# Fused pooled attention, soft MoE and squared ReLU on one core: the turns of pair 0's values a unit later, with smaller pooling parts, later phi loads and more identity products

## The chip, the cores and the metric

The kernel runs on one core of one Trainium2 chip. The metric is the device time in microseconds (us) of one execution. Three executions of the kernel before were timed, and their median stands for it. One more execution was taken by the hardware profiler; all views below are of that one.

## What is computed

Three stages follow each other, all in fp32 (batch 8, 8 heads, 576 positions, head width 64). The reference, cut to what matters:

```python
# 1: attention against keys and values that are means over 8 neighbours (72 keys of a head)
k_p = k.reshape(B, H, Sp, pool, D).mean(axis=3)
v_p = v.reshape(B, H, Sp, pool, D).mean(axis=3)
scores = scale * np.matmul(q, k_p.transpose(0, 1, 3, 2))
scores = scores - np.max(scores, axis=-1, keepdims=True)
attn = np.exp(scores)
attn = attn / (np.sum(attn, axis=-1, keepdims=True) + 1e-09)
x = np.matmul(attn, v_p)                      # as rows: [4608, 512]
# 2: soft mixture of 8 experts with 4 slots each
logits = x @ phi
slot_input = softmax_over_tokens(logits).T @ x
slot_out = relu(slot_input @ w1[e]) @ w2[e]   # for each expert e
x = softmax_over_slots(logits) @ slot_out
# 3: squared ReLU
r = np.maximum(x @ w_in, 0.0)
out = (s * (r * r) + b) @ w_out
```

Only the first 40 us or so of stage 1 are touched by the change.

## The kernel before

**Pairs and units.** The batches go in pairs (4 pairs), and a pair has 9 units (TPP) of 128 by 8 query rows, so there are 36 units U. Unit 4 of a pair (MIXED) holds queries of both batches. Each engine has its own stream of instructions, written out in Python as a loop over steps n, and the streams meet only through semaphores. In step n, unit n has its queries turned (TensorE, line 1748) and kept (ScalarE, 874), unit n - 1 has its scores made (TensorE, 1722, or 1715 for a mixed unit), their maximum taken (VectorE, 1188) and subtracted (1234), unit n - 2 has its exponentials (ScalarE, 945), their sum (VectorE, 1227) and reciprocal (1238) and the multiplication by it (GpSimd, `normalise`, 821), unit n - 3 has its weights turned (TensorE, 1769), and unit n - 4 has its logits made (TensorE, 1628). The subtraction reads the scores out of PSUM, and the scores of the next unit wait for it. An instruction that waits holds everything behind it on its engine.

**Keys and values of a pair.** Each comes in three pieces u of 768 KB. A piece is loaded into one of three buffers (`kvbuf`; `load_kv`, line 672), summed over 8 neighbours, turned on TensorE (`turn_keys`, `turn_values`, 1540) and kept by ScalarE (881, 890). The pieces take the buffers in turn, in the order keys of pair 0, values of pair 0, keys of pair 1, values of pair 1 and so on; piece number c is loaded once piece c - 3 has been summed. So the load of values piece 0 of pair 1 waits until keys piece 0 of pair 1 is summed.

**Who sums.** VectorE sums some pieces in three groups g of about 1 us (1134 for keys, 1155 for values piece 0 of pair 1) and makes the second copy in one more instruction (1138, 1158); values piece 1 of pair 0 it sums in one instruction of three groups (1145, `pool_values`). GpSimd sums the others with `halve` (801) and `pool_rest` (808 and twice 814). The tables in `dve_keys` and `pool_parts` say in which step n each part stands, for pairs 1, 2 and 3; `dve_values` puts the three groups of values piece 0 of pair 1 into steps 5, 6 and 7.

**Values of pair 0.** `value_step` puts their turns at steps 1, 2 and 3. After them, in step 4 (`weights_step`), TensorE multiplies the turned values with phi (`values_phi`, 1563); ScalarE keeps that product, and the logits of unit 0 need it.

**Start.** SyncE issues the loads in the order keys of pair 0, queries (1 MB), phi (two loads), values of pair 0, the mixed queries, the other queries, keys of pair 1. TensorE fills its waits at the start with products of the identity that nothing reads: WARM = 20 ahead of the first keys and START_WARM = 7 behind them (1595).

## Time and profile before

| | |
|---|---|
| three timed executions | 647.83, 650.93 (median), 653.58 us |
| profiled execution, its own time | 647.89 us |
| span of the profiled execution | 646.1 us |
| TensorE busy (PE) | 624.8 us, 97% |
| VectorE busy (DVE) | 481.6 us, 75% |
| ScalarE busy (ACT) | 448.8 us, 69% |
| GpSimd busy (POOL) | 124.8 us, 19% |
| mean granted TensorE clock | 0.993 of full |

The span is the stretch from the first to the last recorded instruction; the execution's own time is 1.8 us longer. TensorE's share is high over the whole program, but it is an average: in the first 40 us the engines wait for each other and for loads, and the granted clock dips there. A row of the timeline gives start, length, engine, line, operation, what is written and read, how many instructions are merged, and in brackets how long the engine was idle before and what ended that idleness. A matrix product in fp32 is recorded as two instructions on TensorE.

### The profile page before, as it was taken

The numbers are of one execution on the slowest core, as the hardware profiler recorded it, in microseconds if no ns is written. First come the engines' busy times: TensorE is split into PE (matmuls) and PEld (weight loads), VectorE is DVE, ScalarE is ACT, GpSimd is POOL, SyncE is SP. The second block draws the span as 40 slices with busy tenths as digits, with TensorE's granted clock in tenths as the row PEclk, the third lists the DMA queues.
The fourth block names the chain that finished last, engine by engine and source line by source line (L and its number), as shares of the span: only waits on it lengthen the run. The fifth ranks groups of instructions, "written<-read, shape, count | busy, mean of one in ns | idle before, by whom it ended". The sixth has DMA issues, their size and how long they took to land.

```text
span 646.1 us, 16685 instructions
## 1 busy us (share of the span) xinstructions
PE 624.8 (97%) x6462; PEld 544.3 (84%) x6462; DVE 481.6 (75%) x796; ACT 448.8 (69%) x754; POOL 124.8 (19%) x126
## 2 busy tenths in 40 slices
PE   7799999999999999999999999999999999999996
PEld 6676777776754348889999999999999999999996
DVE  5888685665446658896788788887888887888876
ACT  2587777777422279996777777777777777777772
POOL 4787897622210020004000000000000000000001
PEclk9799999999999999999999999999999999999999
DMA  9978979683649970001000000000000000000001
GB/s 337 319 222 328 321 240 408 181 323 142 261 164 428 412 299 1 1 1 61 18 23 31 21 16 32 16 32 16 32 16 32 16 32 16 16 32 16 33 18 66
DMA packets 26005, 80.50 MB, mean 125 GB/s; under 512 B 6496, under 2 KB 14688, under 8 KB 23392
## 3 DMA queue, kind: packets, MB, share of 16 engines
q1 hardware_dynamic: 25952, 79.76, 33.1%
q8 instruction: 37, 0.61, 0.4%
q14 instruction: 16, 0.13, 0.1%
HBM read 70.32 MB, written 9.44 MB: 123 GB/s over the span
## 4 chain that ended last, share of the span: by engine, by line
PE 85%; DMA 4%; POOL 4%; DVE 3%; issue 2%; ACT 1%; SPq 0%; DVEq 0%; ACTq 0%; POOLq 0%
PE bank L1996 17%; PE bank L2007 17%; PE bank L1997 17%; PE bank L1901 5%; PE bank L1769 4%; PE bank L1748 2%; PE bank L1628 2%; PE bank L1722 2%; DMA early<-in_moe_w_out_dram 2%; PE bank L1924 2%; PE bank L1927 2%; PE bank L1931 2%; PE bank L1837 2%; PE bank L1861 2%; DMA kvbuf<-in_v_dram 2%
## 5 line engine op out<-in xcount | busy, mean ns | idle before, releaser
L1385 DVE TENSOR_TENSOR lo_sb<-a_sb,hi_sb 128x896 fp32r<-128x896 f32 x128 | 140.1, 1094 | 56.9 <-PE bank L2007 55.5
L1050 ACT ACTIVATE hi_sb<-a_sb 128x896 fp32r<-128x896 f32 x128 | 122.2, 955 | 77.2 <-PE bank L1997 74.7
L1997 PE MATMUL bank<-w_lo,hi_sb 128*128 128x256 f32 x381 | 96.9, 283 | 0.0
L1996 PE MATMUL bank<-w_hi,hi_sb 128*128 128x256 f32 x381 | 96.9, 283 | 0.0
L1035 ACT ACTIVATE a_sb<-r_sb 128x512 f32<-128x512 f32 x144 | 91.1, 632 | 6.4
L2007 PE MATMUL bank<-w_hi,lo_sb 128*128 128x256 f32 x381 | 87.1, 283 | 0.0
L1028 ACT ACTIVATE r_sb<-bank 128x512 f32<-128x512 f32 x144 | 83.7, 581 | 0.0
L1996 PEld LDWEIGHTS bank<-w_hi,hi_sb 128*128 128x128 f32 x381 | 73.1, 192 | 0.0
L1997 PEld LDWEIGHTS bank<-w_lo,hi_sb 128*128 128x128 f32 x381 | 73.1, 192 | 0.0
L861 POOL TENSOR_TENSOR pu_sb<-pu_sb,logits 128x256 f32<-128x256 f32 x1 | 0.7, 742 | 334.5 <-DVE x_sb L1443 334.5
L1996 PE MATMUL bank<-t_early,hi_sb 128*128 128x256 f32 x256 | 64.2, 283 | 0.0
L1997 PE MATMUL bank<-t_early,hi_sb 128*128 128x256 f32 x256 | 64.2, 283 | 0.0
L2007 PEld LDWEIGHTS bank<-w_hi,lo_sb 128*128 128x128 f32 x381 | 64.0, 192 | 0.0
L1996 PE MATMUL bank<-t_late,hi_sb 128*128 128x256 f32 x252 | 63.2, 283 | 0.0
L1997 PE MATMUL bank<-t_late,hi_sb 128*128 128x256 f32 x252 | 63.2, 283 | 0.0
L969 ACT ACTIVATE aT<-bank 72x512 f32<-72x512 f32 x72 | 38.9, 589 | 19.9 <-PE bank L1769 19.9
L1901 PE MATMUL bank<-cT,g_st 128*128 (+1 forms) x256 | 51.5, 283 | 0.0
L821 POOL TENSOR_TENSOR ex<-ex,den 128x576 f32<-128x576 f32 x36 | 41.4, 1150 | 48.6 <-DVE den L1238 48.6
L1188 DVE TENSOR_REDUCE mx<-bank 128x8 f32<-128x576 f32 x36 | 27.2, 756 | 29.7 <-PE bank L1722 22.5
L1996 PEld LDWEIGHTS bank<-t_early,hi_sb 128*128 128x128 f32 x256 | 49.1, 192 | 0.2
L1997 PEld LDWEIGHTS bank<-t_early,hi_sb 128*128 128x128 f32 x256 | 49.1, 192 | 0.0
L1996 PEld LDWEIGHTS bank<-t_late,hi_sb 128*128 128x128 f32 x252 | 48.4, 192 | 0.0
(213 smaller groups left out, 1324.9 us busy)
## 6 DMA issues: line engine op xcount, KB each, us to landing
early_third<-in_moe_w_dram SPq DMA_DIRECT2D x5, 2048.0 KB, 12.1
kvbuf<-in_k_dram SPq DMA_DIRECT2D x12, 768.0 KB, 5.7
kvbuf<-in_v_dram SPq DMA_DIRECT2D x12, 768.0 KB, 6.0
out_dram<-o_sb SPq DMA_DIRECT2D x36, 256.0 KB, 2.3
qbuf<-in_q_dram SPq DMA_DIRECT2D x8, 1024.0 KB, 8.1
early<-in_moe_w_dram SPq DMA_DIRECT2D x4, 2048.0 KB, 10.7
late<-in_moe_w_dram SPq DMA_DIRECT2D x3, 2048.0 KB, 14.7
after_last<-in_moe_w_dram SPq DMA_DIRECT2D x2, 2048.0 KB, 8.2
```

What stands on the lines that cost most here:

```text
L821: pool.tensor_tensor(e, e, r, ALU.mult).then_inc(a_ready, 1)
L969: act.activation(aT[:, HB * g:HB * (g + 1), :], bank[A_B[g]][0:KEYS, :].rearrange("p (a g) -> p a g", a=HB), ACT.Copy).then_inc(aT_kept, 1)
L1028: act.activation(r_sb[:, n % 2, :], h_bank[:, :], ACT.Relu).then_inc(r_ready, 1)
L1035: act.activation(a_sb[:, n % ARING, 0:CH], r_sb[:, n % 2, :], ACT.Square).then_inc(g_ready, 1)
L1050: act.activation(hi_sb[:, n % 2, :], a_sb[:, n % ARING, P:2 * CH], ACT.Copy).then_inc(hi_ready, 1)
L1188: dve.reduce_max(m, scores, AX.X).then_inc(mx_ready, 1)
L1385: dve.tensor_tensor(lo_sb[:, n % 2, :], a_sb[:, n % ARING, P:2 * CH], hi_sb[:, n % 2, :].bitcast(F32), ALU.subtract).then_inc(lo_ready, 1)
L1769: last = pe.transpose(bank[A_B[g]][0:KEYS, P * a:P * (a + 1)], ex[:, ex_slot(U), HB * g + a, 0:KEYS], ident[:, :])
L1901: last = pe.matmul(bank[7][:, PAIR * i:PAIR * (i + 1)], g_st[:, P * f:P * (f + 1)], cT[:, bass.ds(c * PAIR + CH, PAIR)], start=True, stop= ...
L1996: pe.matmul(acc, hi, rhs_hi, start=(k == 0 and (at == AT1 or at % 2 == 1)), stop=False, skip_group_check=True)
L1997: last = pe.matmul(acc, hi, rhs_lo, start=False, stop=False, skip_group_check=True)
L2007: last = pe.matmul(half_bank(odd, at), lo_sb[:, n % 2, P * lhs:P * (lhs + 1)], rhs_hi, start=False, stop=(k == KP - 1), skip_group_check=True)
```

## The change

The numbers that set the order:

```diff
-    START_WARM = 7
+    START_WARM = (9, 3, 3, 4, 2, 3)
...
         def value_step(i, u):
-            return TPP * i - 1 + u if i else u + 1
+            return TPP * i - 1 + u if i else (2, 3, 3)[u]
...
         def value_bank(i, u):
-            return bank[Q_B]
+            return bank[MISC if (i, u) == (0, PIECES - 1) else Q_B]
...
-                steps = ((3, 4, 4), (10, 11, 11), tuple(TPP * PAIRS - 19 + g for g in range(GP)))[i - 1]
+                steps = ((4, 4, 5), (10, 11, 11), tuple(TPP * PAIRS - 19 + g for g in range(GP)))[i - 1]
...
-                steps = ((3, 4, 4, 5, 6, 7, 7, 8), (10, 11, 12, 12, 13, 14, 15, 16, 17, 17),
+                steps = ((4, 4, 5, 5, 6, 7, 7, 8), (10, 11, 12, 12, 13, 14, 15, 16, 17, 17),
```

SyncE (the phi loads), GpSimd (`normalise(0)` between the halves of the last piece) and ScalarE (the second piece of the keys is kept ahead of the first queries):

```diff
             load_q(0, 0)
+            for u in range(PIECES):
+                load_kv(1, 0, u)
             sp.wait_ge(phi_zero, 1)
...
-            for u in range(PIECES):
-                load_kv(1, 0, u)
             load_q(0, 2)
...
-            for which, u in ((0, 1), (1, 0), (1, 2)):
+            for which, u in ((0, 1), (1, 0)):
                 halve(which, 0, u)
                 pool_rest(which, 0, u)
+            halve(1, 0, 2)
+            normalise(0)
+            pool_rest(1, 0, 2)
...
             keep_keys(0, 0)
+            keep_keys(0, 1)
```

VectorE sums values piece 1 of pair 0 in three groups, two in step 1 and one in step 2, and copies once:

```diff
-            def pool_values(u):
+            def pool_values(u, g):
...
-                groups = vp[:, GP * u:GP * (u + 1)]
-                dve.reduce_sum(groups[:, :, 0, :], kvbuf[:, slot].rearrange("p g (r d) -> p g d r", r=POOL),
-                               AX.X).then_inc(v_pooled_dve, 1)
-                dve.wait_ge(v_pooled_dve, 1)
-                dve.reduce_sum(groups[:, :, 1, :], groups[:, :, 0, :].unsqueeze(3), AX.X).then_inc(v_pooled_dve, 1)
+                dve.reduce_sum(vp[:, GP * u + g, 0, :], kv_groups(slot, g), AX.X).then_inc(v_pooled_dve, 1)
+                if g == GP - 1:
+                    groups = vp[:, GP * u:GP * (u + 1)]
+                    dve.wait_ge(v_pooled_dve, GP)
+                    dve.tensor_copy(groups[:, :, 1, :], groups[:, :, 0, :]).then_inc(v_pooled_dve, 1)
...
-                if n == 1:
-                    pool_values(1)
+                for g in ((), (0, 1), (2,))[n] if n < GP else ():
+                    pool_values(1, g)
```

TensorE:

```diff
             turn_keys(0, 0, 0)
-            for _ in range(START_WARM):
-                pe.matmul(bank[A_B[0]][:, 0:P], ident[:, :], ident[:, :], start=True, stop=True)
+            fill_start(START_WARM[0])
+            turn_keys(0, 1, 0)
+            fill_start(START_WARM[1])
...
                 if n == 0:
-                    turn_keys(0, 1, 0)
                     turn_keys(0, 2, 0)
+                if n < GP:
+                    fill_start(START_WARM[2 + n])
...
                     turn_values(i, u, n)
+                if n == 2:
+                    fill_start(START_WARM[5])
```

How the rows move on each engine, at the places that matter. On TensorE, from the first keys to the weights of unit 0 (kp, qbuf, vp: summed keys, queries, summed values; ex: the attention weights; ident x7 and the like: identity products). Before:

```order
L1540 MATMUL bank<-ident,kp 128x128 x3
L1595 MATMUL bank<-ident 128x128 x7
L1748 MATMUL bank<-ident,qbuf 128x128 x4
L1540 MATMUL bank<-ident,kp 128x128 x6
L1722 MATMUL bank_2<-k_sb,qT 64x72 x16
L1748 MATMUL bank<-ident,qbuf 128x128 x4
L1540 MATMUL bank<-ident,vp 128x128 x3
L1722 MATMUL bank_2<-k_sb,qT 64x72 x16
L1748 MATMUL bank<-ident,qbuf 128x128 x4
L1540 MATMUL bank<-ident,vp 128x128 x3
```

In the changed kernel, on the same engine, the line numbers 3 to 8 higher:

```order
L1756 MATMUL bank<-ident,qbuf 128x128 x4
L1543 MATMUL bank<-ident,kp 128x128 x3
L1598 MATMUL bank<-ident 128x128 x3
L1730 MATMUL bank_2<-k_sb,qT 64x72 x16
L1756 MATMUL bank<-ident,qbuf 128x128 x4
L1598 MATMUL bank<-ident 128x128 x4
L1730 MATMUL bank_2<-k_sb,qT 64x72 x16
L1756 MATMUL bank<-ident,qbuf 128x128 x4
L1598 MATMUL bank<-ident 128x128 x2
L1543 MATMUL bank<-ident,vp 128x128 x3
L1598 MATMUL bank<-ident 128x128 x3
L1730 MATMUL bank_2<-k_sb,qT 64x72 x16
```

The scores of unit 1 now stand ahead of the first turn of values; ahead of these rows stand keys x3, identity products x9, keys x3 and identity products x3. The other two turns of values come in one (x6) behind the weights of unit 0.

On VectorE, steps 4 and 5, with what each row waits for (kp: keys of pair 1 being summed; vp: values of pair 1; kv_in0: the load of the first buffer). Before, without the waits:

```order
L1134 TENSOR_REDUCE kp<-kvbuf 128x64 x2
L1138 TENSOR_REDUCE kp<-kp 128x3x64
L1188 TENSOR_REDUCE mx<-bank_2 128x8
L1227 TENSOR_REDUCE den<-ex 128x8
L1234 TENSOR_TENSOR ex<-bank_2,mx 128x8x72
L1238 RECIPROCAL den<-den 128x8
L1155 TENSOR_REDUCE vp<-kvbuf 128x64
L1179 COPY logits<-bank 128x64
```

In the changed kernel:

```order
L1137 TENSOR_REDUCE kp<-kvbuf 128x64 [waits kT_ready,kv_in0] x2
L1191 TENSOR_REDUCE mx<-bank_2 128x8 [waits s_ready,sx_ready]
L1230 TENSOR_REDUCE den<-ex 128x8 [waits a_ready,e_ready]
L1237 TENSOR_TENSOR ex<-bank_2,mx 128x8x72 [waits mx_ready]
L1241 RECIPROCAL den<-den 128x8 [waits sum_ready]
L1137 TENSOR_REDUCE kp<-kvbuf 128x64 [waits kT_ready,kv_in0]
L1141 TENSOR_REDUCE kp<-kp 128x3x64 [waits k_pooled]
L1158 TENSOR_REDUCE vp<-kvbuf 128x64 [waits vT_ready,kv_in0]
L1182 COPY logits<-bank 128x64 [waits lg_ready]
```

The last group of the keys and the row that completes them moved behind the reciprocal of unit 3; the first group of the values of pair 1, which is loaded into the same buffer, now comes directly behind them.

## Rows read from the trace of the kernel before

**Rows 1.** Windows: busy us (count) of PE, PEld, DVE, ACT, POOL; clock, DMA share, GB/s.
```profile
20.00:40.00 20.00, 17.73 (x257) 13.88 (x260) 15.25 (x27) 14.04 (x29) 14.76 (x17) 0.84 0.77 279
40.00:60.00 20.00, 19.11 (x371) 14.76 (x367) 17.60 (x35) 16.09 (x34) 17.15 (x16) 1.00 0.83 272
...
282.00:646.00 364.00, 358.79 (x2964) 357.35 (x2962) 293.80 (x433) 269.25 (x398) 9.66 (x8) 1.00 0.07 26
```

**Rows 2.** Timeline of TensorE, from the first fill to the scores of unit 6.
```profile
8.85 1.73 PE L1595 MATMUL bank<-ident 128*128 128x128 f32 x14
...
12.13 0.66 PE L1748 MATMUL bank<-ident,qbuf 128*128 128x128 f32 x4 [1.55 <-DMA qbuf<-in_q_dram]
...
14.33 0.73 PE L1722 MATMUL bank<-k_sb,qT 64*64 64x72 f32 x32 [0.89 <-ACT k_sb L881]
...
18.41 0.55 PE L1540 MATMUL bank<-ident,vp 128*128 128x128 f32 x3 [2.77 <-POOL vp L814]
...
18.89 0.73 PE L1722 MATMUL bank<-k_sb,qT 64*64 64x72 f32 x32
...
24.56 1.91 PE L1769 MATMUL bank<-ident,ex 128*72 128x128 f32 x8
...
26.27 0.62 PE L1540 MATMUL bank<-ident,vp 128*128 128x128 f32 x3
...
32.59 0.73 PE L1715 MATMUL bank<-k_sb,qT 64*64 64x72 f32 x32
...
37.91 1.07 PE L1769 MATMUL bank<-ident,ex 128*72 128x128 f32 x8
...
39.84 0.73 PE L1722 MATMUL bank<-k_sb,qT 64*64 64x72 f32 x32 [0.55 <-DVE ex L1234]
```

**Rows 3.** Timeline of VectorE, steps 1 and 4 to 6.
```profile
15.12 0.76 DVE L1188 TENSOR_REDUCE mx<-bank 128x8 f32<-128x576 f32 x1 [2.36 <-PE bank L1722]
...
16.58 2.80 DVE L1145 TENSOR_REDUCE vp<-kvbuf 128x192 f32<-128x1536 f32 x1
...
29.86 1.97 DVE L1134 TENSOR_REDUCE kp<-kvbuf 128x64 f32<-128x512 f32 x2
...
31.86 0.35 DVE L1138 TENSOR_REDUCE kp<-kp 128x192 f32<-128x192 f32 x1
...
33.46 0.76 DVE L1188 TENSOR_REDUCE mx<-bank 128x8 f32<-128x576 f32 x1 [1.24 <-PE bank L1715]
...
35.47 0.19 DVE L1238 RECIPROCAL den<-den 128x8 f32<-128x8 f32 x1
...
36.51 1.06 DVE L1155 TENSOR_REDUCE vp<-kvbuf 128x64 f32<-128x512 f32 x1 [0.85 <-DMA kvbuf<-in_v_dram]
...
37.62 0.74 DVE L1188 TENSOR_REDUCE mx<-bank 128x8 f32<-128x576 f32 x1
...
39.62 0.18 DVE L1238 RECIPROCAL den<-den 128x8 f32<-128x8 f32 x1
```

**Rows 4.** Timeline of GpSimd: end of keys piece 1, values piece 0, `normalise(4)`.
```profile
9.97 1.14 POOL L814 TENSOR_TENSOR kp<-kvbuf 128x192 f32<-128x192 f32 x2
...
14.25 1.81 POOL L801 TENSOR_TENSOR kvbuf<-kvbuf 128x768 f32<-128x768 f32 x1 [3.14 <-DMA kvbuf<-in_v_dram]
...
16.14 0.99 POOL L808 TENSOR_TENSOR kvbuf<-kvbuf 128x384 f32<-128x384 f32 x1
...
17.21 1.14 POOL L814 TENSOR_TENSOR vp<-kvbuf 128x192 f32<-128x192 f32 x2
...
39.89 1.15 POOL L821 TENSOR_TENSOR ex<-ex,den 128x576 f32<-128x576 f32 x1 [0.82 <-DVE den L1238]
```

**Rows 5.** Timeline of SyncE's queue: the two phi loads.
```profile
2.76 3.56 SPq L700 DMA_DIRECT2D phi_bd<-in_moe_phi_dram  x2
```

**Rows 6.** The chain that ended last: the loads of values piece 0, pairs 0 and 1.
```profile
8.44 5.75 DMA kvbuf<-in_v_dram
...
32.24 4.24 DMA kvbuf<-in_v_dram
```

More of the change, by code:

```diff
@@ L533, in values_pooled @@
             if values_by_dve(i, u):
-                return v_pooled_dve, (GP + 3 if i else 2)
+                return v_pooled_dve, (2 * (GP + 1) if i else GP + 1)
             return v_pooled, 2 * (PIECES * i + u - (1 if i else 0)) if i else u + 2
@@ L821, in normalise @@
                 pool.tensor_tensor(e, e, r, ALU.mult).then_inc(a_ready, 1)
-            for which, u in ((0, 1), (1, 0), (1, 2)):
+            for which, u in ((0, 1), (1, 0)):
                 halve(which, 0, u)
                 pool_rest(which, 0, u)
+            halve(1, 0, 2)
+            normalise(0)
+            pool_rest(1, 0, 2)
             for n in range(STEPS):
-                if 0 <= n - 2 < UNITS:
+                if 0 < n - 2 < UNITS:
                     normalise(n - 2)
@@ L950, in _ @@
                 if n == 0:
-                    keep_keys(0, 1)
                     keep_keys(0, 2)
@@ L1156, in pool_values_group @@
                 if g == GP - 1:
-                    dve.wait_ge(v_pooled_dve, GP + 2)
+                    dve.wait_ge(v_pooled_dve, 2 * GP + 1)
                     dve.tensor_copy(vp[:, 0:GP, 1, :], vp[:, 0:GP, 0, :]).then_inc(v_pooled_dve, 1)
@@ L1592, in _, with fill_start @@
                 pe.matmul(bank[S_B[0]][:, 0:P], ident[:, :], ident[:, :], start=True, stop=True)
+            def fill_start(times):
+                for _ in range(times):
+                    pe.matmul(bank[A_B[0]][:, 0:P], ident[:, :], ident[:, :], start=True, stop=True)
             turn_keys(0, 0, 0)
-            for _ in range(START_WARM):
-                pe.matmul(bank[A_B[0]][:, 0:P], ident[:, :], ident[:, :], start=True, stop=True)
+            fill_start(START_WARM[0])
+            turn_keys(0, 1, 0)
+            fill_start(START_WARM[1])
             def fold_logits(U):
```

## The prediction

> **What bounds the kernel now.** I read the windows first. From 40 us on TensorE is busy nearly all the time (19.11 of 20 us, later 358.79 of 364) at full clock, while 20 to 40 us shows 17.73 and a mean granted clock of 0.84 [rows 1]. The change touches only the stretch before 40 us. The later stages run off semaphores of this one, so I take what is won or lost by the scores of unit 6 to reach the end one for one.
>
> Then the timelines, engine by engine. TensorE takes its stream in order, and the turn of values piece 0 stands ahead of the scores of unit 1. It waits 2.77 us for GpSimd, which starts summing that piece at 14.25, when its load has landed, and ends at 18.35 [rows 2, 4]. So the scores of unit 1 come at 18.89, 4.56 us after those of unit 0, where a unit later takes about 3.6 us (32.59 to 39.84 for two) [rows 2]. Behind that wait the clock falls to 1.2 GHz: a mean of 0.84 over 20 us is 6.4 us at half [rows 1]. Eight turns of weights take 1.91 us there against 1.07 at full clock [rows 2]. VectorE is the second thing to watch: its row of the keys of pair 1 ends the wait for a buffer, and the chain passes from it through a load of 4.24 us back to VectorE [rows 3, 6].
>
> **The start, up to the scores of unit 4.** One product of fill is two recorded instructions, 14 of them 1.73 us, so 0.25 us each at most [rows 2].
> - *Keys ahead of queries.* Nine products end near 11.0, under the wait for keys piece 1, which GpSimd sums by 11.1 (9.97 + 1.14 [rows 4]). Turn and three products then reach to about 12.2, so the queries are turned at 12.2 instead of 12.13 [rows 2]. ScalarE has one copy of keys less behind the queries, about 0.4 us. The scores of unit 0 come at about 14.0 instead of 14.33. Bounds: 0 and 0.9 us, the wait on that row [rows 2].
> - *Phi behind the values.* The two phi issues hold SyncE for 3.56 us [rows 5]. SyncE now has them after the values. The queries and the values may land some tenths earlier, but the fill already covers 12.13, and the turn of piece 0 waits for the queries of unit 2 (below). I take 0. Bounds: 0.6 us won at most (phi is 64 KB beside 1 MB of queries); the mixed queries are issued 3.6 us later and are wanted only near 25 us, nothing lost.
> - *Values a unit later.* Maximum and subtraction of unit 0 end 1.46 us after they start (15.12 to 16.58) [rows 3], so at 16.3 now, and the scores of unit 1 follow at about 16.4 instead of 18.89. That is the wait removed: 2.5 us there.
> - *What is late next.* VectorE now sums two groups of values piece 1 first, 1.97 us [rows 3], so the maximum of unit 1 starts at 18.25 and its reciprocal of unit 0 at 20.25 (2.0 us from maximum to reciprocal, 37.62 to 39.62 [rows 3]). GpSimd multiplies unit 0 from 20.5 to 21.65, and only then finishes values piece 2: from 808 to the end of 814 is 2.21 us (16.14 to 18.35) [rows 4], so 23.9. The last turn of values comes at 23.95 instead of 26.27 [rows 2]. Cutting the 2.80 us sum in three costs nothing more, three groups being 3.0 and the last copy about as long as before.
> - From that turn on nothing is changed in kind: 6.3 us to the scores of unit 4 (26.27 to 32.59) [rows 2]. These come at 30.3. **Gain so far 2.3 us.** Bounds: 0 if the clock falls as before, 4.0 if the piece-2 chain goes as early as TensorE could take it.
> - *More identity products.* 24 instead of 7. 17 more cost 4.2 us at most, all in waits of TensorE: 12 ahead of the queries, 3 under ScalarE's copies of the keys, 4 under VectorE's first maximum, 2 and 3 beside unit 1. I take 0 and expect the clock to stay full through 20 to 26 us; the gain above has that in it.
>
> **The keys of pair 1, a step later.** This is the largest term, and it is a loss. VectorE's groups stood at steps 3, 4, 4 and now stand at 4, 4, 5. Before, all three and the second copy were done at 32.21, SyncE issued values piece 0 of pair 1 into that buffer at 32.24, and it landed 4.24 us later [rows 3, 6], while VectorE did the maximum, sum, subtraction and reciprocal of step 5 (33.46 to 35.66). It waited 0.85 us for it [rows 3]. Now the third group stands behind that reciprocal, and directly behind it, in the same step, the first group of the values that need the same buffer. Nothing of VectorE's lies between, so the whole load is bare. Counted from the scores of unit 4 (S4):
> - reciprocal ends at S4 + 3.07 (35.66 - 32.59); one group 0.99, second copy with its gap 0.38: load issued at S4 + 4.4;
> - landed at S4 + 8.7; group of values to the maximum of unit 5 takes 1.11 (36.51 to 37.62), so that maximum is at S4 + 9.8, before at S4 + 5.03;
> - the scores of unit 6 follow 2.22 us after it (37.62 to 39.84) [rows 2, 3].
>
> That is +4.75 us. Queued behind the waiting group are the maximum, sum, subtraction and reciprocal of step 6; TensorE waits for them with the scores of unit 6, GpSimd with `normalise(4)`, at 39.89 before [rows 4]. From there GpSimd is busy 17.15 of 20 us [rows 1], so it makes up little. Bounds: the load is never seen below 4.24 nor above 5.75 [rows 6], so between 4.7 and 6.3; below that only if VectorE reaches the third group earlier, and it can't before S4's scores are read. VectorE idles instead at 29.4 to 31.1, where the third group could have stood.
>
> The Trainium skill ("DMA: Bandwidth & Descriptors", section on the anatomy of one DMA) gives a load about 2 us whatever its size plus bytes over 436 GB/s, fitted on GpSimd's path: an estimate of 3.8 us for 768 KB. The row says 4.24. By the page the loss is 0.4 smaller, and no load can be made to fit the gap.
>
> **The clock behind that wait.** TensorE runs out of work: behind the turn of the keys at S4 + 4.4 it has about one unit's work, 3.6 us, so it ends near S4 + 8.0, and the scores of unit 6 come at S4 + 12.0. That is 4 us idle, longer than the 2.77 us behind which the clock fell before [rows 1, 2]. I expect a second fall to 1.2 GHz. At half clock work is about 1.8 times as long (1.91 over 1.07 [rows 2]), so a unit of 3.6 us costs up to 2.9 more. GpSimd's own pace covers part. Bounds 0 and 5.8 (6.4 us as before are two units); I take 1.4, half a unit, since the work lost over 6.4 us at half is 3.2 and some half of it is covered.
>
> The Trainium skill ("TensorE: Matmul & The Clock Gate", part on PE-mode transpose) says transposes don't count as activity as products do. By that rule the attention stage, full of transposes, would not get its clock back soon and the term would near 5.8; the rows show 1.00 in 40 to 60 us, so I give it little.
>
> **Sum.** -2.3 + 4.75 + 1.4 = +3.85 us. The profiled span of 646.1 becomes 650, its own time 647.89 becomes 651.7. That execution was 3.0 us below the median of 650.93, so for the median I say 654.7.
>
> **Rivals.**
> - *Not slower: the wait is covered after all.* If units 5 and 6 have slack that I don't see, or the third group comes into the idle 29.4 to 31.1 through a unit 4 that is later than I think, the 4.75 shrinks below the start's gain. With all of it gone the time is 650.93 - 2.3 = 648.6. It decides from the point where the bare load is under 2.3 us. For it: the start really loses 2.77 us before. Against: the order on VectorE, which nothing can pass. 0.2.
> - *Slower by over 1%: the clock stays low for two units behind the wait.* 4.75 - 2.3 + 5.8 = +8.2, so 659.1; it decides once the fall costs more than 4.1 us. For it: the longer idle time. Against: GpSimd is the slower engine there. 0.15.
> - *The change doesn't do at the start what it says*: the clock falls near 20 us all the same, or values piece 2 is as late as before. Then 0 instead of -2.3: 657.0. 0.1.
> - My forecast, the load bare and the clock costing 0 to 2.8: 0.55.
>
> **The numbers.** Measurements of this kernel tell about 1%, 6.5 us, from no change. Forecast, covered case and lost start lie within it; the low clock case lies above it. Slower by over 1% takes that case and a little of the third (0.17), faster only a start better than its bound (0.03), the rest is within 1%. The range runs from 647.5, the covered case with its spread, to 659.5.
>
> **What would show it.** In the changed kernel: scores of unit 1 at about 16.4 and of unit 4 at about 30.3; a wait of VectorE's first group of pair 1's values on the load of 4 us or more, where 0.85 stood; scores of unit 6 near 42.3 at full clock up to there; a granted clock under 1 between 42 and 50 us instead of 20 to 26. If VectorE waits under 1 us there, the main step is wrong. If the scores of unit 4 come later than 31.5, the start is.

## The result: slower by 1.8%, outside the range

| | median of 6 | lowest to highest | profiled execution | its span | mean clock |
|---|---|---|---|---|---|
| before | 648.28 us | 647.28 to 653.58 | 647.89 us | 646.1 us | 0.993 |
| after | 660.96 us | 659.88 to 663.85 | 660.36 us | 658.6 us | 0.989 |

The changed kernel takes 1.0177 times as long (95% interval 1.0147 to 1.0207). The forecast was 654.7 us. The direction of the sum was right, and its size was a third of what came: +3.85 us forecast, +12.5 us between the two spans.

I call the start of the scores of unit n Sn. These starts, read off the timelines of TensorE, show where the time goes:

| | S1 | S4 | S6 | S7 | S15 | S16 | S17 | S35 |
|---|---|---|---|---|---|---|---|---|
| before | 18.89 | 32.59 | 39.84 | 43.34 | 76.29 | 80.91 | 85.75 | 163.37 |
| after | 16.95 | 33.88 | 46.46 | 51.47 | 83.56 | 89.14 | 98.15 | 175.67 |
| difference | -1.9 | +1.3 | +6.6 | +8.1 | +7.3 | +8.2 | +12.4 | +12.3 |

There are three losses: 3.2 us between S1 and S4, 6.8 between S4 and S7, and some 5 between S15 and S17. The last is in a stretch that the prediction never looked at.

Windows of the changed kernel (beside [rows 1]; the fields are busy us and count of PE, PEld, DVE, ACT, POOL, then clock, DMA share and GB/s):

```profile
20.00:40.00 20.00, 14.27 (x226) 11.13 (x225) 12.86 (x21) 11.37 (x23) 14.12 (x13) 0.91 0.72 229
40.00:60.00 20.00, 17.02 (x261) 12.04 (x259) 14.03 (x27) 11.91 (x24) 14.41 (x15) 0.83 0.66 213
60.00:80.00 20.00, 19.89 (x346) 14.85 (x349) 15.16 (x33) 16.01 (x34) 15.69 (x15) 1.00 0.89 333
80.00:100.00 20.00, 16.22 (x297) 11.11 (x287) 9.52 (x20) 11.08 (x24) 14.71 (x15) 0.91 0.79 243
```

and the kernel before from 80 to 100 us:

```profile
80.00:100.00 20.00, 19.11 (x386) 14.89 (x382) 14.63 (x30) 14.63 (x34) 17.82 (x18) 1.00 0.81 268
```

There is less of the low clock in 20 to 40 us (0.91, where 0.84 stood), and it is new in 40 to 60 us (0.83, where 1.00 stood). Narrower windows of the changed kernel show three stretches at half clock (1.2 GHz), one of them still at the start and two in 40 to 60 us:

```profile
26.40:29.60 3.20, 3.13 (x42) 2.66 (x42) 0.93 (x2) 1.53 (x4) 1.12 (x2) 0.50 0.94 309
40.20:43.40 3.20, 3.20 (x20) 1.85 (x19) 0.25 (x1) 1.17 (x2) 1.97 (x3) 0.50 0.98 392
47.00:50.20 3.20, 3.20 (x31) 1.82 (x24) 3.03 (x6) 1.02 (x3) 2.82 (x3) 0.50 0.42 73
```

From 80 to 100 us comes the surprise: TensorE is busy 16.22 of 20 us, where 19.11 stood, and its clock falls once more (0.50 from 94.8 to 98.0 us).

The start, on TensorE (beside [rows 2]):

```profile
16.95 0.73 PE L1730 MATMUL bank<-k_sb,qT 64*64 64x72 f32 x32 [0.28 <-DVE ex L1237]
...
24.29 1.07 PE L1778 MATMUL bank<-ident,ex 128*72 128x128 f32 x8 [2.09 <-POOL ex L821]
...
26.47 0.90 PE L1543 MATMUL bank<-ident,vp 128*128 128x128 f32 x3 [0.78 <-POOL vp L814]
...
33.88 0.73 PE L1723 MATMUL bank<-k_sb,qT 64*64 64x72 f32 x32
...
46.46 0.95 PE L1730 MATMUL bank<-k_sb,qT 64*64 64x72 f32 x32 [2.57 <-DVE ex L1237]
```

The 2.77 us wait ahead of the scores of unit 1 is gone. A wait of 2.09 us for GpSimd's multiplication of unit 0 has come in its place, and the last turn of values comes at 26.47, where it was at 26.27. GpSimd itself (beside [rows 4]) and SyncE's queue (beside [rows 5]):

```profile
14.65 1.82 POOL L801 TENSOR_TENSOR kvbuf<-kvbuf 128x768 f32<-128x768 f32 x1 [3.06 <-DMA kvbuf<-in_v_dram]
...
21.33 1.81 POOL L801 TENSOR_TENSOR kvbuf<-kvbuf 128x768 f32<-128x768 f32 x1 [2.55 <-DMA kvbuf<-in_v_dram]
...
23.09 1.15 POOL L821 TENSOR_TENSOR ex<-ex,den 128x576 f32<-128x576 f32 x1
```

```profile
13.10 1.41 SPq L702 DMA_DIRECT2D phi_bd<-in_moe_phi_dram  x2
```

GpSimd waits 2.55 us for values piece 2 and starts on it at 21.33. In the kernel before it started without a wait, at once behind piece 0:

```profile
18.31 1.83 POOL L801 TENSOR_TENSOR kvbuf<-kvbuf 128x768 f32<-128x768 f32 x1
```

VectorE in steps 5 and 6 (beside [rows 3]):

```profile
36.86 0.98 DVE L1137 TENSOR_REDUCE kp<-kvbuf 128x64 f32<-128x512 f32 x1
37.87 0.35 DVE L1141 TENSOR_REDUCE kp<-kp 128x192 f32<-128x192 f32 x1
...
43.15 1.04 DVE L1158 TENSOR_REDUCE vp<-kvbuf 128x64 f32<-128x512 f32 x1 [4.92 <-DMA kvbuf<-in_v_dram]
...
44.24 0.75 DVE L1191 TENSOR_REDUCE mx<-bank 128x8 f32<-128x576 f32 x1
```

The last group of keys, the second copy, and then nothing for 4.92 us, where 0.85 us stood. This is the bare load of the forecast. The chain that ended last names it, and the third loss too (beside [rows 6]):

```profile
12.73 8.53 DMA kvbuf<-in_v_dram
...
38.26 4.87 DMA kvbuf<-in_v_dram
...
91.02 2.93 issue
```

"issue" stands for time in which the engine waited for nothing that the profile shows. TensorE around it:

```profile
83.56 0.59 PE L1730 MATMUL bank<-k_sb,qT 64*64 64x72 f32 x18
85.01 0.47 PE L1730 MATMUL bank<-k_sb,qT 64*64 64x72 f32 x14 [0.85 <-issue]
85.41 0.66 PE L1756 MATMUL bank<-ident,qbuf 128*128 128x128 f32 x4
86.00 0.64 PE L1636 MATMUL bank<-aT,vphi 72*32 72x256 f32 x8
86.57 1.07 PE L1778 MATMUL bank<-ident,ex 128*72 128x128 f32 x8
87.47 0.49 PE L1543 MATMUL bank<-ident,kp 128*128 128x128 f32 x3
87.89 0.70 PE L1668 MATMUL bank<-ex,dl 128*32 128x292 f32 x8
88.52 0.33 PE L1673 MATMUL bank<-ex,dl 64*32 64x73 f32 x8
88.78 0.43 PE L1613 MATMUL bank<-fold,l 128*64 128x32 f32 x8
89.14 0.73 PE L1730 MATMUL bank<-k_sb,qT 64*64 64x72 f32 x32
89.80 0.65 PE L1756 MATMUL bank<-ident,qbuf 128*128 128x128 f32 x4
90.38 0.63 PE L1631 MATMUL bank<-aT,vphi 72*32 72x64 f32 x27
93.94 0.31 PE L1631 MATMUL bank<-aT,vphi 72*32 72x64 f32 x5 [2.93 <-issue]
94.19 1.55 PE L1778 MATMUL bank<-ident,ex 128*72 128x128 f32 x8
```

Both halts lie inside a group of 32 equal products, whose semaphores had all come for the first of them. Between the two halts stand 14 + 4 + 8 + 8 + 3 + 8 + 8 + 8 + 32 + 4 + 27 = 124 recorded products, and as many loads of weights: 248 instructions, to which come the few that a profile doesn't record. The last row is at the low clock (1.55 us where 1.07 stood at 86.57).

The DMA view holds a queue of its own for instructions. Its line for the whole run, then for 82.4 to 82.6 us, then for 91.4 to 91.6 us (packets, MB, share):

```profile
q8 instruction: 37, 0.61, 0.4%
...
q8 instruction: 1, 0.02, 28.2%
...
q8 instruction: 1, 0.02, 31.7%
```

One packet is 0.61 MB / 37 = 16 KB. Between 81 and 94 us there are these two only, and TensorE goes on at 85.01 and 93.94, each time 2.4 to 2.5 us behind the start of one. The view does not say for which engine a packet is. I read this as TensorE waiting for its next block of instructions; the experiments below test it.

The kernel before has one short halt in this stretch:

```profile
85.51 0.31 PE L1605 MATMUL bank<-fold,l 128*64 128x32 f32 x4 [0.48 <-issue]
```

### The profile page after: what moved, and what is told of

Same layout as the page of the kernel before. It is cut to its first block, busy times and chain, and to the rows that moved or that the text cites. A ratio compares the mean times of both kernels' runs of the same rounds, so it can differ in the third digit from the quotient of the medians.

```text
span 658.6 us, 16755 instructions
## 1 busy us (share of the span) xinstructions
PE 632.5 (96%) x6496; PEld 549.9 (84%) x6496; DVE 483.0 (73%) x798; ACT 449.4 (68%) x754; POOL 124.7 (19%) x126
## 4 chain that ended last, share of the span: by engine, by line
PE 86%; DMA 5%; DVE 3%; issue 2%; POOL 1%; ACT 1%; SPq 0%; DVEq 0%; ACTq 0%; POOLq 0%
PE bank L2007 16%; PE bank L2018 16%; PE bank L2008 16%; PE bank L1778 5%; PE bank L1912 5%; PE bank L1730 3%; PE bank L1636 3%; PE bank L1756 3%; DMA early<-in_moe_w_out_dram 2%; DMA kvbuf<-in_v_dram 2%; PE bank L1935 2%; PE bank L1938 2%; PE bank L1942 2%; PE bank L1848 2%; PE bank L1872 2%
```

## The experiments

I split the change into four parts. **T** is the turns: the places of the values' turns, the summing in smaller parts, `normalise(0)` ahead of `pool_rest`, keys turned ahead of queries. **K** is the keys of pair 1 a step later. **P** is phi behind the values. **M** is 24 identity products behind the first keys in the place of 7 (with the 20 of WARM, 44 in all in the place of 27). All ratios are against executions of the kernel before on the same chip.

| run | parts | median us | ratio, 95% interval | S4 | S6 | S35 |
|---|---|---|---|---|---|---|
| changed kernel | T K P M | 660.96 | 1.0177 (1.0147 to 1.0207) | 33.88 | 46.46 | 175.67 |
| e1_keys_back | T P M | 657.8 | 1.0137 (1.0081 to 1.0193) | 31.99 | 41.11 | 171.30 |
| e3_phi_back | T K M | 659.75 | 1.0168 (1.0106 to 1.0231) | 30.38 | 43.22 | 175.03 |
| e4_few_products | T K P | 656.1 | 1.0112 (1.0081 to 1.0144) | 32.73 | 44.66 | 169.94 |
| e2_keys_late_alone | K | 656.93 | 1.0111 (1.0077 to 1.0145) | 33.84 | 46.02 | 175.89 |
| e9_turns_keys_late | T K | 654.34 | 1.0083 (1.0056 to 1.0111) | 31.55 | 43.62 | 167.11 |
| e8_turns_products | T M | 651.39 | 1.0024 (0.9961 to 1.0088) | 31.01 | 39.11 | 164.52 |
| e6_turns_phi | T P | 648.43 | 0.9985 (0.9937 to 1.0034) | 33.15 | 40.92 | 163.91 |
| e5_turns_alone | T | 647.76 | 0.9970 (0.9919 to 1.0021) | 31.38 | 38.96 | 160.95 |
| e7_products_in_before | M alone | 650.54 | 1.0018 (0.9970 to 1.0065) | 31.07 | 38.84 | 166.11 |

The lower intervals are wide, and where two of them overlap, the difference of the medians alone shows nothing. The S columns are of one profiled execution each. That of e2_keys_late_alone was some 3 us above its own median, so its S35 is high.

### The bare load

Undone in the changed kernel, and done alone in the kernel before:

```diff
 # e1_keys_back (changed kernel); e2_keys_late_alone has the reverse in the kernel before
-                steps = ((4, 4, 5), (10, 11, 11), ...
+                steps = ((3, 4, 4), (10, 11, 11), ...
-                steps = ((4, 4, 5, 5, 6, 7, 7, 8), ...
+                steps = ((3, 4, 4, 5, 6, 7, 7, 8), ...
```

> The changed kernel with the tables of the keys' groups and GpSimd's parts of pair 1 as before (3, 4, 4 and 3, 4, 4, 5, ...). Theory A (three separate losses: a late start, the load of pair 1's values bare on VectorE, and a halt of TensorE near 91 us): the wait of 4.92 us on the first group of values falls under 1.5 us, and the scores of unit 6 come 4 to 5 us earlier than in the changed kernel (46.46), so about 42. The time is 4 to 5 us below the changed kernel if the later halt stays (about +8 against before), 9 to 10 below if it goes with the shifted times. Rival B (all of the loss follows from the late start, and VectorE would have waited anyway because the chain is bound elsewhere): under 2 us gained.

> The kernel before with only those two tables changed (keys' groups at 4, 4, 5). Theory A: VectorE waits 4 us or more at the first group of pair 1's values, scores of unit 6 at about 44.6 instead of 39.84, the time 4.5 to 7 us above before (the upper end with a fall of the clock behind the wait). Rival B: within 1.5 us of before.

Alone it costs 7.6 us (656.93 against 649.29), and the wait is there at its full size:

```profile
42.73 1.02 DVE L1155 TENSOR_REDUCE vp<-kvbuf 128x64 f32<-128x512 f32 x1 [4.54 <-DMA kvbuf<-in_v_dram]
```

Taking it out of the changed kernel gave back only 3.2 us, and a wait stays:

```profile
37.78 1.05 DVE L1158 TENSOR_REDUCE vp<-kvbuf 128x64 f32<-128x512 f32 x1 [2.73 <-DMA kvbuf<-in_v_dram]
...
88.05 0.43 PE L1631 MATMUL bank<-aT,vphi 72*32 72x64 f32 x5 [2.38 <-issue]
```

So I missed with e1_keys_back: I had looked for a wait under 1.5 us. Keys piece 0 of pair 1 itself landed late there (VectorE waited 1.43 us for it at 27.26), which made the next load late, and the halt near 90 us stayed (2.38 us, with the clock at half around it). The 3.2 us themselves are hardly clear of the noise: the two intervals overlap.

### Phi and the products

```diff
 # e3_phi_back (changed kernel): the two phi loads again ahead of the values
-            for u in range(PIECES):
-                load_kv(1, 0, u)
             sp.wait_ge(phi_zero, 1)
...
+            for u in range(PIECES):
+                load_kv(1, 0, u)
```

```diff
 # e4_few_products (changed kernel)
-    START_WARM = (9, 3, 3, 4, 2, 3)
+    START_WARM = (7, 0, 0, 0, 0, 0)
```

> The changed kernel with the phi loads ahead of the values again, as before. Theory P (phi's 128-byte and the mixed queries' 256-byte packets behind the last piece of values keep it from landing: it landed at 21.3 in the changed kernel and at 18.1 before): the piece lands near 18.5, GpSimd starts it right behind piece 0, the scores of unit 4 come at 30.3 to 31 instead of 33.88, 3 us gained. Rival Q (the slow load is chance of that one profile, packets of 6 KB took longer all through it): the piece lands near 18 to 19 in other runs of the changed kernel too, and putting phi back gains under 1 us.

> The changed kernel with 7 identity products behind the first keys and none elsewhere, so TensorE has as many instructions as before. Theory I (the halt of 2.93 us in the middle of one group at 91 us is TensorE waiting for its next instructions, whose load of 16 KB stands behind the bulk loads; 34 more instructions have moved the place of that load): the halt goes or moves, and 3 to 5 us are gained after 80 us, unless the clock falls at the start without the products, which costs up to 2.5 us before 30 us. Rival J (the halt comes from the later time at which TensorE meets the loads of pair 2, not from its count of instructions): the halt stays near 90 us and the time is the changed kernel's or up to 2.5 us above.

With phi ahead again, values piece 2 was there 2.3 us earlier and the scores of unit 4 came at 30.38, which is the 30.3 of the forecast. But the time fell by 1.2 us only, which is within the noise. In the profiles 1.3 of the 3.5 us of lead went at the bare load and the clock behind it, and 2.1 more between S17 and S18, behind the second halt. These are the places in e3_phi_back, VectorE first, then TensorE:

```profile
39.93 1.01 DVE L1158 TENSOR_REDUCE vp<-kvbuf 128x64 f32<-128x512 f32 x1 [5.21 <-DMA kvbuf<-in_v_dram]
...
43.22 1.24 PE L1730 MATMUL bank<-k_sb,qT 64*64 64x72 f32 x32 [4.40 <-DVE ex L1237]
...
90.69 0.43 PE L1631 MATMUL bank<-aT,vphi 72*32 72x64 f32 x5 [2.11 <-issue]
```

TensorE ran its next unit at the low clock throughout (S6 to S7 6.1 us; 5.0 in the changed kernel), and from 90 to 100 us its clock was 0.50 (S17 to S18 6.3 us; 4.1 in the changed kernel).

With 7 products again, 4.9 us were gained, and here the two intervals do not overlap. 1.8 us of it stood at S6. Most of the rest is in the stretch of the two halts (S17 came at 91.64, 6.5 us earlier): TensorE is busy 18.97 of the 20 us from 80, at clock 1.00, and in the place of the 2.93 us halt stands a short one, some products further on, where the kernel before has its own:

```profile
91.40 0.31 PE L1613 MATMUL bank<-fold,l 128*64 128x32 f32 x4 [0.48 <-issue]
```

### Each part beside the turns

With T alone, with each other part added, and with M in the kernel before:

```diff
 # e7_products_in_before (kernel before): 17 more, 5 behind the first keys, 12 in the 2.77 us wait
-    START_WARM = 7
+    START_WARM = 12
...
+                if n == 1:
+                    for _ in range(12):
+                        pe.matmul(bank[A_B[0]][:, 0:P], ident[:, :], ident[:, :], start=True, stop=True)
```

e5_turns_alone is the changed kernel with the edits of e1_keys_back, e3_phi_back and e4_few_products together; e6_turns_phi, e8_turns_products and e9_turns_keys_late leave out one of these three.

> The changed kernel with three parts undone together: pair 1's tables as before, phi ahead of the values, 7 products as before. What is left is the turns of pair 0's values a unit later, piece 1 in groups, normalise(0) between, the second keys ahead of the queries. Theory A (the loss is the sum of the bare load, phi behind the values and TensorE's late instructions; the later turns by themselves win): scores of unit 4 at 30 to 31.5 (the clock may fall without the products), wait for pair 1's values under 2 us, no halt over 1.5 us near 90, and the time 1 to 3 us below before. Rival R (the later turns themselves cost, through GpSimd's last piece of values and the sums of unit 0): 2 us or more above before.

> As the last, but with phi behind the values as in the change. Theory P (phi behind the values holds up piece 2 and the keys of pair 1): piece 2 is started near 20.7 instead of 18.5 to 19, VectorE waits for the keys or values of pair 1 by 2 us more, and the time is 2 to 3.5 us above that of the turns alone. Rival Q: within 1 us of it.

> The kernel before with 17 more identity products, put where TensorE waits anyway (5 more behind the first keys, 12 ahead of the first turn of values), nothing else changed. Theory I (34 more instructions move the loads of TensorE's instructions to where they stand behind bulk loads): a halt of 2 us or more in the middle of a group near 85 to 92 us, as in every run so far with 24 products and in none with 7, and 2 to 5 us lost there; against that the clock stays full at 20 to 26 us, worth up to 2.4 us. In all 0 to 4 us above before. Rival J (the halt comes with the times at which TensorE meets the loads, not with its count of instructions): no such halt, and the time is 0 to 2.4 us below before.

> The turns alone plus the change's 24 products. Theory I: the halt near 85 to 92 us is there, the clock at 20 to 40 us is full, and the time is 1 to 4 us above the turns alone. Rival J: no halt, and the time is at or below that of the turns alone.

> The turns alone (which took 647.8 us beside 649.0 of before) plus the tables of pair 1 a step later, phi ahead, 7 products. Theory A (the bare load costs the same wherever it is added: 4.2 to 5 us at the scores of unit 6 and a fall of the clock behind it): 5 to 8 us above the turns alone, scores of unit 4 at about 31.4, of unit 6 near 43.5. Rival (the bare load was costly only because phi or the products had moved things): under 3 us above.

The turns by themselves lead by 1.2 us at S4 and 2.4 at S35 in the profile, and their median is 0.3% below the kernel before, which its interval doesn't tell from nothing. K on top of them costs 6.6 us (654.34 against 647.76); the profiles say the same, 167.11 - 160.95 = 6.2 us at S35. M on top of them costs 3.6 us, though S6 is as early as without (39.11 and 38.96); the intervals overlap, but the profiles show the same 3.6 us at S35. In the kernel before M moved S6 forward by 1.0 us and kept the clock at 1.00 from 20 to 40 us, as I had it in the forecast. Its last scores still came 2.7 us later in the profile, while the median (650.54) can't be told from no change. What eats the gain is the same pair of halts, and a third one further on. The pair in e8_turns_products:

```profile
76.86 0.47 PE L1730 MATMUL bank<-k_sb,qT 64*64 64x72 f32 x14 [1.13 <-issue]
...
84.43 0.31 PE L1631 MATMUL bank<-aT,vphi 72*32 72x64 f32 x5 [1.56 <-issue]
```

and in e5_turns_alone, with 7 products, a single one at another place:

```profile
84.42 0.31 PE L1613 MATMUL bank<-fold,l 128*64 128x32 f32 x4 [0.70 <-issue]
```

The third halt is 1.28 us at 140.30 in e8_turns_products and 1.75 us at 140.35 in e7_products_in_before. The kernel before has one of 0.77 us at 147.82, and e5_turns_alone has none there. In e8_turns_products the pair accounts for 2.3 of the 3.6 us (S15 to S17). In e7_products_in_before the pair takes 2.5 us, and the third halt, with a fall of the clock behind it (0.50 from 141.8 to 145.0), 3.4.

P on top of T costs 0.7 us, within the noise. Together with T the table has every combination of K, P and M, and the price of each part hangs on the others. By the medians K costs 6.6 us next to T alone, 7.7 with P, 8.4 with M and 3.2 with both. M costs 3.6, 5.4 with K, 9.4 with P and 4.9 with both; P costs 0.7, 1.8 with K, 6.4 with M and 1.2 with both.

### Does the place of the halt follow the number of instructions?

If the halts come at edges of blocks of instructions, the place must move with the count, whatever the time. e10_same_count has the changed kernel's products in their waits and takes as many out ahead of the first keys, so that 27 stand in all, as before:

```diff
 # e10_same_count (T, with products in the waits)
-    WARM = 20
+    WARM = 14
...
-    START_WARM = (9, 3, 3, 4, 2, 3)
+    START_WARM = (2, 0, 3, 3, 2, 3)
```

> The turns alone with 27 identity products in all, as many as before (20 + 7), but placed otherwise: 14 ahead of the first keys, then 2, 0, 3, 3, 2, 3 at the places of the change. Theory I (it is the number of instructions on TensorE ahead of the halt that places it, not where the products stand): no halt over 1 us in a group near 84 us, as in the turns alone, while the clock at 20 to 40 us is near 1.00 where it was 0.84; the time is 0.5 to 2 us below that of the turns alone, and 1.5 to 3 us below before. Rival: the halt of 1.5 us or more returns with a start at full clock, and the time is 2 us above the turns alone.

```profile
85.53 0.31 PE L1613 MATMUL bank<-fold,l 128*64 128x32 f32 x4 [0.76 <-issue]
```

The place is that of e5_turns_alone, to the product, and the two halts of 1.1 and 1.6 us are gone. 17 products are 34 recorded ones and 34 loads of weights, 68 instructions, and by about that number the edge lies earlier in the changed kernel: from behind the 27th product of line 1631 to the first of line 1613 stand 5 + 8 + 3 + 8 + 8 = 32 products, 64 with their weights, and a few instructions that a profile doesn't record. The other kernels bear it out. Of the nine kernels with 27 products, eight halt right ahead of the 4 products of that line (1605 in the numbering of before) and one (e14_before_matrix) does not halt there at all. All seven with 44 halt first, in this stretch, ahead of the last 14 products of a group of scores, and in five of them the second halt is ahead of the last 5 of the logits' products.

The gain that I expected did not come (649.68, ratio 1.0008, 0.9988 to 1.0028). With fewer products ahead the clock fell in the first 20 us (0.83), and the scores of unit 0 came at 15.36; by S17 the kernel was 1.1 us behind e5_turns_alone. In the profile another 3.2 us went at a halt of 1.32 us at 147.99, with the clock at 0.50 from 148.8 to 152.0 behind it. The halt is at the place of the one of 0.77 us in the kernel before.

### Why does phi behind the values make piece 2 late?

My theory was that phi's small packets, right behind those of values piece 2, held these up. e11_phi_last is e6_turns_phi with phi another two query loads later:

```diff
 # e11_phi_last
-            sp.wait_ge(phi_zero, 1)
...
             load_q(0, 2)
             load_q(0, 1)
+            sp.wait_ge(phi_zero, 1)
...
```

> The turns alone with the phi loads behind both loads of queries instead of directly behind the values. Theory P (what holds up piece 2 of the values are phi's 128-byte packets right behind it; the mixed queries' 256-byte ones stood there before and did not): GpSimd starts piece 2 by 19.0, the scores of unit 4 come at 31 to 31.5, the time is within 1 us of the turns alone. Rival (anything more that is issued while piece 2 is on its way holds it up, or phi ahead of the values speeds them for another reason): piece 2 at 20.5 or later, scores of unit 4 at 33.

GpSimd started piece 2 at 20.27 and S4 was 32.34, so nearly as late: the theory falls. The time was 650.18 us (ratio 1.0022, 0.9990 to 1.0053), no different from the kernel before. What stays is a pattern over the 16 profiled kernels. With phi ahead of the values GpSimd starts piece 2 between 18.3 and 20.0 us (9 kernels and the one before), with phi behind them between 20.3 and 21.3 (the changed kernel and 5 others). Two kernels with the same loads in the same order (e5_turns_alone 18.40, e9_turns_keys_late 19.98) differ by 1.6 us, so part of it is chance from run to run. The mechanism stays open.

### Are bulk loads what makes the instruction block late?

In the changed kernel SyncE issues a 2 MB matrix at 75.7 us and the keys of pair 3 from 81.8, and the DMA share from 80 to 90 us reads 1.08, which is full. If the block of instructions has to wait among these, then fewer bytes there must bring it earlier.

```diff
 # e12_matrix_later (changed kernel); e13_turns_products_matrix: in e8_turns_products; e14_before_matrix: in the kernel before
                 load_matrix((EXPERTS - 1, 2)[i - 2])
+                if i == 3:
+                    load_matrix(1)
...
-                load_matrix((1, 3)[i - 2])
+                if i == 3:
+                    load_matrix(3)
```

> The changed kernel with one 2 MB load of an expert's matrix (issued at 75.7 us, ahead of the queries and keys of later pairs) moved behind the next pair's keys and queries; all else, the 24 products too, as changed. Theory I with its cause (TensorE halts at 84 and 91 us because the 16 KB load of its next instructions stands behind bulk loads): with 2 MB less in front of it the halt of 2.93 us falls under 1.5 us, the clock in 86 to 96 us stays at 1.00, and the time is 3 to 5 us below the changed kernel. Rival J (the halt is in the instructions' load itself or in something else than the queue of bulk loads): the halt stays at 2 us or more and the time within 1.5 us of the changed kernel.

> The turns alone plus 24 products (651.4 us, halts of 1.13 and 1.56 us, clock full from 20 us on) with the same 2 MB load moved. Theory I: halts near 76 and 84 us under 0.8 us each, the time 1.5 to 3 us below that kernel, so 648.5 to 650, at or under before. Rival J: 651 or more.

> The kernel before with only that load moved. Theory I: before has no halt over 0.8 us near 85, so nothing much to win: within 1.5 us of before. Rival K (the move wins by relieving the keys and queries, whatever TensorE's instructions do): 2 us or more below before, and then the two runs beside it say less of the halts.

Windows of e12_matrix_later:

```profile
86.00:96.00 10.00, 10.00 (x212) 7.53 (x214) 7.23 (x16) 7.75 (x19) 8.68 (x10) 1.00 0.26 82
108.00:128.00 20.00, 15.25 (x217) 11.55 (x215) 6.74 (x17) 8.80 (x18) 8.97 (x8) 0.79 0.99 377
```

and its timeline, of TensorE and then of GpSimd:

```profile
83.14 0.47 PE L1733 MATMUL bank<-k_sb,qT 64*64 64x72 f32 x14 [1.41 <-issue]
...
117.71 1.80 POOL L804 TENSOR_TENSOR kvbuf<-kvbuf 128x768 f32<-128x768 f32 x1 [8.61 <-DMA kvbuf<-in_v_dram]
```

From 86 to 96 us the DMA share is 0.26 (0.84 in the changed kernel), TensorE is busy without a gap (7.07 of 10 us in the changed kernel), and unit 16 takes 4.3 us instead of 9.0. Its instruction packets start at 80.2, 85.9 and 90.4 us, 5.8 and 4.5 apart; in the changed kernel the two start 9.0 apart, and TensorE used up the first in 6 us. The wait for a block can also be read from the end of the first halt to the start of the next packet: 6.5 us in the changed kernel and 5.2 to 6.0 in the other four with 44 products and the matrix in its place, but 2.8 in both kernels where it was moved. So the second halt is there because the block is loaded late, and it is loaded on time once the bulk loads are away. The first halt, at 83.14, stayed (1.41 us), and at 78.14 in e13_turns_products_matrix too (1.68 us); the moved load doesn't reach that far forward, and its cause I have not shown. As a whole these kernels are no cure. The 2 MB were put in front of values that are wanted at 109 us, GpSimd waits 8.61 us for them, and the kernel ends at 666.43 us (ratio 1.0256, 1.0183 to 1.033); e13_turns_products_matrix at 662.25 (1.0199, 1.0136 to 1.0262). Even the kernel before loses 2.4 us by it (651.78, 1.0053, 1.0013 to 1.0094).

No version was clearly faster than the kernel before. The nearest is e5_turns_alone.

## Why the prediction was wrong, step by step

**The bare load: right, in mechanism and price.** 4.75 us were forecast and 1.4 for the clock behind it, 6.15 together. From S4 to S6 the changed kernel takes 12.58 us and the one before 7.25, so +5.3. The parts: a load of 4.87 us where 4.24 was used, and the maximum at S4 + 10.36 where 9.8 was forecast. S6 to S7 has 1.5 us more, the clock. Added to four kernels, this part cost 7.6 (to the kernel before), 6.6 (to T), 7.7 (to T and P: 656.1 against 648.43) and 8.4 us (to T and M); only where P and M both stood already was it 3.2. The Trainium skill's estimate for this load ("DMA: Bandwidth & Descriptors") was 3.8 us; the trace does not agree, the load took 4.87 us, and VectorE's wait alone was 4.3 to 5.2 us in the six kernels with K.

**The clock behind it: right in price, partly by chance.** The clock fell behind the wait, and unit 6 took 1.5 us longer, where 1.4 was forecast. But TensorE stood idle for 2.57 us there and not 4, because a stretch at half clock from 40.2 to 43.4 us made the unit ahead of the wait longer. That first fall lay under VectorE's wait and the second lasted from 47.0 to 50.2 us; together they are the 0.83. From 60 to 80 us the clock is 1.00 again. The Trainium skill's rule on transposes ("TensorE: Matmul & The Clock Gate", part on PE-mode transpose) was read in the forecast as keeping it low through the attention stage; the trace does not agree with that reading, and real products stand between the transposes.

**The start: the step "Phi behind the values ... I take 0" failed.** Its bounds were 0.6 us won and nothing lost; it lost. There was nothing to win: before, phi's issues had ended at 6.32 us, and SyncE issued the values only at 8.44, when VectorE had summed the first keys [rows 5, 6]; in the changed kernel it was 8.95. And I looked only at when phi and the mixed queries are wanted and not at what the order does to the values ahead of them. Piece 2 was ready at 21.3 instead of 18.3, so GpSimd finished it at 26.4 instead of 23.9. S4 came at 33.88 instead of 30.3: 2.5 us of this miss is the late piece, and 1.1 us came behind it, where the clock, which was to stay full, was at half from 26.4 to 29.6 (7.4 us from the last turn of values to S4, 6.3 forecast). With phi ahead both were gone (e3_phi_back: clock 1.00 from 20 to 40 us, S4 30.38), though in e5_turns_alone, with 7 products, the clock was at half from 19.4 to 26.2 us all the same, and S4 was 31.38. Two smaller readings were off too. The keys ahead of the queries brought nothing (the scores of unit 0 at 14.46, where 14.0 was forecast and 14.33 stood), so those of unit 1 came at 16.95 and not at 16.4. And the last copy of values piece 1 took 1.46 us, where 0.35 stood. How dear the 3.6 us were is less clear. Between e8_turns_products and e1_keys_back phi costs 6.4 us, between e5_turns_alone and e6_turns_phi 0.7, between e3_phi_back and the changed kernel 1.2.

**"24 instead of 7 ... all in waits. I take 0": failed, and it is the larger miss.** The products are hidden where they stand, and there they even do what they should (e7_products_in_before: clock 1.00, S6 1.0 us earlier). They cost time 60 us later, because they make the stream longer and so shift the edges of its blocks. They cost 3.6 us in e8_turns_products (by medians whose intervals overlap), 4.9 in the changed kernel, and 9.4 between e6_turns_phi and e1_keys_back.

**"What is won or lost by the scores of unit 6 reaches the end one for one": failed.** It is the assumption under all the sums. +6.6 us at S6 became +12.3 at S35, -1.0 in e7_products_in_before became +2.7, and -3.2 in e3_phi_back against the changed kernel became -0.6 (each in one profile). From 40 us on I had read TensorE's share (19.11 of 20) as "nothing happens here"; but the stretch holds loads of 2 MB, block edges and GpSimd's deadlines, and each of them turns a shift into another loss.

In a sum: forecast -2.3 + 4.75 + 1.4 = +3.85; measured +1.3 (start) + 5.3 + 1.5, less 0.8 given back to S15, + 5.1 (halts and the clock behind them) - 0.1 = +12.3. The start makes 3.6 us of the miss and the halts 5.1 of it. The parts do not add up over the kernels (M costs from 3.6 to 9.4 us by what stands beside it), so no single share of the 12.5 us can be given to each.

Of the rivals, the lost start was real, but together with the bare load and not in its place; 657.0 for it stops at the scores of unit 6. The rival of a clock that stays low for two units was right only in its direction (659.1).

## What to carry to other kernels

When the last reader of a buffer and the first reader of what is loaded into it next stand back to back on one engine, the whole load is bare, and its length can be read before the change is made (4.24 us forecast, 4.3 to 5.2 us of wait in six kernels). Instructions that fill a wait are free there only: they lengthen the engine's stream, and where its next block of instructions then comes due among bulk loads, as at 85 to 94 us here, the engine halts. And a shift at the start must be followed through every later stretch with heavy loads before it is carried to the end one for one.

## What the runs showed of the hardware

- **TensorE halts for its own instructions.** In 20 halts of 0.5 to 2.9 us between 74 and 95 us, in 15 of the 16 kernels, all put down to "issue", 12 of them inside a group of equal products and 8 at the head of one, TensorE went on 2.2 to 3.0 us after a 16 KB packet had started on the instruction queue (for example 82.6 to 85.01 and 91.6 to 93.94 in the changed kernel, 92.4 to 94.78 in e2_keys_late_alone, 83.0 to 85.53 in e10_same_count). The Trainium skill ("Runtime: NRT & Kernel Launch", instruction fetch mechanics) has blocks of 16 KiB or 256 instructions, loaded while the one before runs, with a cost that is "mostly hidden". The size agrees with 16 KB and 248 counted instructions, and most packets do pass without a halt (22 packets and 4 halts in the first 190 us of the changed kernel). These four are not hidden; the longest is 2.93 us.
- **The clock may fall around a halt.** In the ten microseconds from 86 to 96 us, with the 2.93 us halt, the mean is 0.93, and eight turns of weights took 1.55 us, where 1.07 stood in the unit before. The length of the halt alone does not decide it: 1.32 us at 147.99 in e10_same_count had a fall behind it, while in e8_turns_products, with halts of 1.13, 1.56 and 1.28 us, the clock was 1.00 from 20 to 186 us.
- **A load's place is not its time.** GpSimd started values piece 2 at 18.40 in one kernel and waited for it until 19.98 in another that orders all its early loads alike. And one matrix of 2 MB, moved behind the next pair's keys and queries, opened a wait of 8.61 us that ended at 117.71.
